# Split weights of the second MLP: kept in memory and fetched, or split anew for every chunk

**Profile.** One profiled execution on the slowest core, in us unless ns is written; L12 is line 12 of the kernel. 1 busy time (PEld: TensorE's weight loads), 2 busy tenths in 40 slices (PEclk: granted clock), 3 DMA queues, 4 the chain that ended last, 5 costly groups with the idle time before them and its releaser, 6 DMA issues.

```text
span 1009.9 us, 15142 instructions
## 1 busy us (share of the span) xinstructions
PE 993.9 (98%) x5742; PEld 920.7 (91%) x5742; DVE 667.3 (66%) x1061; ACT 466.8 (46%) x964; POOL 270.1 (27%) x264
## 2 busy tenths in 40 slices
PE   8999999989999999999999999999999999999998
PEld 7999999888999999999999999998898899889887
DVE  7888888769877644446544458788776555664453
ACT  7999999944433432114232126544443223332232
POOL 3668688964640000000000042234100100000000
PEclk9999999999999999999999999999999999999999
DMA  6555445538878585545555543766776555475432
GB/s 148 118 120 129 118 120 124 174 101 329 313 270 322 203 320 224 214 188 198 212 224 190 188 177 137 250 235 251 265 281 250 178 188 206 157 250 193 185 122 104
DMA packets 95575, 201.33 MB, mean 199 GB/s; under 512 B 62096, under 2 KB 72336, under 8 KB 82576
## 3 DMA queue, kind: packets, MB, share of 16 engines
q1 hardware_dynamic: 94448, 200.11, 57.1%
q10 hardware_dynamic: 1056, 0.26, 0.1%
HBM read 139.46 MB, written 56.17 MB: 194 GB/s over the span
## 4 chain that ended last, share of the span: by engine, by line
PE 74%; DVE 1%; issue 0%
PE ps_h L1051 40%; PE ps_y L1097 20%; PE ps_y L1078 14%; DVE Wh L1552 0%; DVE X L1756 0%; DVE kept L1520 0%; DVE y_sb L1775 0%; DVE X L1539 0%; DVE val L1539 0%
## 5 line engine op out<-in xcount | busy, mean ns | idle before, releaser
L1051 PE MATMUL ps_h<-xs_hi,Wh 128*128 128x384 f32 x1680 | 431.5, 337 | 4.2 <-DVE Wh L1552 1.3
L1051 PEld LDWEIGHTS ps_h<-xs_hi,Wh 128*128 128x128 f32 x1680 | 302.9, 188 | 28.4 <-DVE Wh L1552 2.9
L1097 PE MATMUL ps_y<-Wo,u_hi 128*128 128x512 f32 x576 | 179.1, 392 | 0.0
L1051 PE MATMUL ps_h<-xs_lo_t,Wh 128*128 128x384 f32 x480 | 161.4, 336 | 0.0
L1078 PE MATMUL ps_y<-u_hi,Wo 128*128 128x512 f32 (+1 forms) x576 | 143.8, 336 | 0.1
L1319 ACT ACTIVATE X<-X 128x768 f32<-128x768 f32 x84 | 70.8, 843 | 151.2 <-DVE X L1535 115.7
L1051 PE MATMUL ps_h<-xs_lo_b,Wh 128*128 128x384 f32 x360 | 120.8, 335 | 0.0
L1291 ACT ACTIVATE kept<-ps_h 128x384 f32<-128x384 f32 x60 | 29.1, 485 | 195.9 <-PE ps_h L1051 195.9
L1097 PEld LDWEIGHTS ps_y<-Wo,u_hi 128*128 128x128 f32 x576 | 105.8, 188 | 12.0
L1097 PE MATMUL ps_y<-Wo,u_lo 128*128 128x512 f32 x288 | 114.2, 397 | 0.0
L1078 PEld LDWEIGHTS ps_y<-u_hi,Wo 128*128 128x128 f32 x576 | 101.1, 188 | 7.2 <-issue 0.4
(11 more groups left out here) (102 smaller groups left out, 1671.0 us busy)
## 6 DMA issues: line engine op xcount, KB each, us to landing
Wh<-wh_kept SPq DMA_DIRECT2D x40, 1792.0 KB, 7.3
wh_kept<-Wh SPq DMA_DIRECT2D x19, 1792.0 KB, 9.2
Wo<-wo_kept SPq DMA_DIRECT2D x28, 1024.0 KB, 6.1
wo_kept<-Wo SPq DMA_DIRECT2D x14, 1024.0 KB, 6.7
raw<-in_moe_w_out SPq DMA_DIRECT2D x14, 512.0 KB, 4.1
o_sum<-o_both SPq DMA_DIRECT2D x32, 144.0 KB, 2.5
rcp_cols<-rcp_rows SPq DMA_DIRECT2D x32, 144.0 KB, 3.4
k_nat<-in_k SPq DMA_DIRECT2D x32, 128.0 KB, 2.6
```

The source lines that it names most:

```text
L1051: last = pe.matmul(bank(m, b), slot[:, part, w, kt, :], moving, start=first and kt == 0 and j == 0, stop=kt == 1 and j == 2, skip_group_ch ...
L1097: last = pe.matmul(ps_y[:, t * BANK:(t + 1) * BANK], u[r % 2][:, f, toks], slot[:, part, f, :], start=first_in_chunk(r) and f == 1 and j == 0,
```

**Timings so far.**

| what | value |
|---|---|
| time, median of 3 runs (range) | 1011.94 us (1009.6 to 1012.62) |
| the profiled execution: time, span | 1011.69 us, 1009.9 us |
| busy: TensorE / VectorE / ScalarE / GpSimd | 993.9 / 667.3 / 466.8 / 270.1 us |
| DMA moved | 201.33 MB, mean 199 GB/s |
| issues of split hidden weights, 1792 KB each | 40 fetches, 19 stores |
| issues of split output weights, 1024 KB each | 28 fetches, 14 stores |

**Computes.**

```python
# q, k, v: (4, 8, 576, 64); masked in blocks of 64
attn = softmax(q @ k.T / sqrt(64), mask) @ v            # -> x: 2304 tokens x 512
g = x @ w_gate                                          # (512, 1536)
y = (silu(g) * (x @ w_val)) @ w_out                     # first MLP, d_ff = 1536
h = y @ w2_in                                           # (512, 2048)
out = where(h > 0, h, exp(min(h, 0)) - 1) @ w2_out      # second MLP, d_ff = 2048
```

**Modification.** The memory for split weights holds those of the first MLP alone. All three chunks of the second MLP load the raw weights, sum and split them; none of its split weights is stored or fetched. The sequence of loads on the queue of SyncE runs to the end, with the store of each finished chunk's output among them, and VectorE subtracts the last output weights ahead of the last pair's activation.

```diff
--- before.py
+++ after.py
@@ -70,8 +70,8 @@
 
     rcp_rows = nc.dram_tensor("rcp_rows", (PAIRS, 2, S), FP32, kind="Internal").ap()
 
-    wh_kept = nc.dram_tensor("wh_kept", (2 * NP1 + NP2, P, 28 * P), FP32, kind="Internal").ap()
-    wo_kept = nc.dram_tensor("wo_kept", (NP1 + NP2, P, 4 * DM), FP32, kind="Internal").ap()
+    wh_kept = nc.dram_tensor("wh_kept", (2 * NP1, P, 28 * P), FP32, kind="Internal").ap()
+    wo_kept = nc.dram_tensor("wo_kept", (NP1, P, 4 * DM), FP32, kind="Internal").ap()
 
     ctx = ExitStack()
     with ctx:
@@ -316,28 +316,31 @@
 
 
         def splits(r):
-            return chunk_of(r) == 0
+            return chunk_of(r) == 0 or r >= PAIRS1
+
+        def keeps(r):
+            return chunk_of(r) == 0 and r < PAIRS1
 
         def pair_with(m):
             return m // 2 if m < 2 * PAIRS1 else m - PAIRS1
 
         def hidden_id(m):
-            return m % (2 * NP1) if m < 2 * PAIRS1 else 2 * NP1 + pair_of(pair_with(m))
+            return m % (2 * NP1) if m < 2 * PAIRS1 else 2 * NP1 + m - 2 * PAIRS1
 
         def out_id(r):
-            return pair_of(r) + (0 if r < PAIRS1 else NP1)
+            return pair_of(r) if r < PAIRS1 else NP1 + r - PAIRS1
 
 
 
         def kept_by(m):
 
-            return sum(slot_of(i) == slot_of(m) and splits(pair_with(i)) for i in range(m + 1)) + (slot_of(m) == 0)
+            return sum(slot_of(i) == slot_of(m) and keeps(pair_with(i)) for i in range(m + 1)) + (slot_of(m) == 0)
 
         def fetched_by(m):
             return sum(slot_of(i) == slot_of(m) and not splits(pair_with(i)) for i in range(m + 1))
 
         def out_kept_by(r):
-            return sum(i % 2 == r % 2 and splits(i) for i in range(r + 1))
+            return sum(i % 2 == r % 2 and keeps(i) for i in range(r + 1))
 
         def out_fetched_by(r):
             return sum(i % 2 == r % 2 and not splits(i) for i in range(r + 1))
@@ -560,18 +563,18 @@
             def fetch_hidden(m):
                 before = before_in_slot[m]
                 sp.wait_ge(prod_done, 7 * (before + 1))
-                if splits(pair_with(before)):
+                if keeps(pair_with(before)):
                     at_least(sp, slot_kept[slot_of(m)], 16 * kept_by(before))
-                source = m - 2 * NP1 * (pair_with(m) // NP1) if m < 2 * PAIRS1 else m - NP2 * chunk_of(pair_with(m))
+                source = m % (2 * NP1)
                 at_least(sp, slot_kept[slot_of(source)], 16 * kept_by(source))
                 sp.dma_start(Wh[slot_of(m)][:, :, :, :, :].rearrange("p a w k f -> p (a w k f)").bitcast(FP32), wh_kept[hidden_id(m)])\
                     .then_inc(slot_in[slot_of(m)], 16)
 
             def fetch_out(r):
                 sp.wait_ge(out_done, out_at(r - 2, 0, out_tiles(r - 2) - 1))
-                if splits(r - 2):
+                if keeps(r - 2):
                     at_least(sp, wo_kept_done[r % 2], 16 * out_kept_by(r - 2))
-                source = r - (NP1 if r < PAIRS1 else NP2) * chunk_of(r)
+                source = r % NP1
                 at_least(sp, wo_kept_done[source % 2], 16 * out_kept_by(source))
                 sp.dma_start(Wo[r % 2][:, :, :, :].rearrange("p a f d -> p (a f d)").bitcast(FP32), wo_kept[out_id(r)])\
                     .then_inc(wo_in[r % 2], 16)
@@ -662,17 +665,8 @@
                 fetch_out(r)
             for u in range(SPLIT1 + 3, len(units)):
                 load_unit(u)
-                keep_unit(u - 3)
-            fetch_hidden(PAIRS1 + PAIRS1 + NP2)
-            keep_unit(len(units) - 3)
-            keep_unit(len(units) - 2)
-            for r in range(PAIRS1 + NP2, FPAIRS):
-                if r + 1 < FPAIRS:
-                    fetch_hidden(PAIRS1 + r + 1)
-                if r == PAIRS1 + NP2:
-                    keep_unit(len(units) - 1)
-                fetch_out(r)
-                if pair_of(r) == 1:
+                what, r = units[u]
+                if what == "out" and r > PAIRS1 + 2 and pair_of(r) == 2:
                     store(chunk_of(r) - 1)
 
             for t in range(TT):
@@ -1255,7 +1249,7 @@
                 if what == "out":
                     if i > 1:
                         act.wait_ge(out_done, out_at(i - 2, 0, out_tiles(i - 2) - 1))
-                        if splits(i - 2):
+                        if keeps(i - 2):
                             act.wait_ge(wo_kept_done[i % 2], 16 * out_kept_by(i - 2))
                     else:
                         at_least(act, pv_done, 4 * PAIRS)
@@ -1780,6 +1774,7 @@
                 pair1(r)
             for r in range(PAIRS1, FPAIRS):
                 pair2(r)
+            out_lo(FPAIRS - 1)
             activated(FPAIRS - 1, 1)
             activated(FPAIRS - 1, 0)
             u_to_lo(FPAIRS - 1, 1)
```

**Forecast.** TensorE was taken to bound the kernel: nothing back for fetches, 0 to 0.5 us at two chunk ends plus about 0.3 at the end, so 0.3 to 0.8 on 1011.94, predicting 1012.4 us (1010.3 to 1014.6).

**Effect.** New time over old: 1.0033, so close to no change.

| | before | after |
|---|---|---|
| time, median of 20 runs (range) | 1010.21 us (1008.58 to 1013.49) | 1013.55 us (1012.56 to 1016.78) |
| span of the profiled execution | 1009.9 us | 1010.9 us |
| first to last start of an output matmul of the second MLP | 641.79 to 1006.27: 364.48 us | 639.52 to 1007.25: 367.73 us |
| DMA moved | 201.33 MB | 148.91 MB |

The ratio after to before is 1.0033, 95% interval 1.0026 to 1.0040: slower by about 3.3 us. The second MLP alone is 3.25 us longer, close to the difference of the medians (3.34).

A forecast was written before the change was run, and what follows sets the result against it.

The forecast's parts named there:

- nothing comes back for the fetches: Second MLP: fetches do not set the pace, so removing some 1.8 MB and 1 MB a pair of traffic gains nothing.
- an ordinary pair carries the splitting: Sixteen pairs of about 15.5 us: VectorE's added 3.6 us a pair fits, as in the first chunk, without TensorE stalling.
- the chunk ends: Two chunk ends, second MLP: VectorE's activation up to 0.5 us later, about TensorE's room; together 0 to 0.5 us.
- The rival: Chunk ends and copy-out pairs: GpSimd slows VectorE, TensorE waits about 2 us each, 1017 us; slower by over 0.3%: 0.11.
- The tail: Very end: subtracting the last output weights ahead of the last activation, 1.2 us, costs about 0.3 us.

**Why the prediction was near, and where it missed.**

The prediction was 1012.4 us with a range of 1010.3 to 1014.6; measured were 1013.55 us, a ratio of 1.0033 (1.0026 to 1.0040). The outcome given a chance of 0.84 was a change within 0.3%; the measured ratio lies just past that line, and its interval reaches over it on both sides. The cost over the kernel before was given as 0.3 to 0.8 us where it is 3.3. That the time came within 1.2 us is in part luck: the sum stood on 1011.94 us, the median of three runs of the kernel before, and the median of twenty is 1010.21. On that base the same sum gives 1010.5 to 1011.0 us, 2.5 to 3.0 us short.

**The cause.** Splitting the weights anew makes TensorE lose 1.40 us at each of the two chunk ends of the second MLP, because VectorE comes out of the chunk end 1.54 us late, and 0.46 us at the very end. VectorE is that late because GpSimd's sums run beside its added subtractions: with those sums cut to a few columns it was 0.30 us late and the two pairs lost 0.15 us each. With VectorE's subtractions for the next hidden weights cut to a few columns at those two ends alone, the kernel took 1010.98 us, 1.0004 of before, and the second MLP 2.80 us less than after the change. With the last output weights split earlier as well it took 1010.37 us, 0.9994 of before, with no wait of TensorE in the second MLP.

**Right: nothing comes back for the fetches.** The prediction said that TensorE sets the pace with or without fetches. 52 MB of traffic less, the DMA's busy share down from 0.69 to 0.21 in the stretch from 680 to 705 us, and TensorE still starts 126 matmuls in 25 us. The Trainium skill, page SBUF — State Buffer, section Who interferes with whom, says that a DMA never contends with a compute engine; by that rule, too, the removed traffic is worth nothing to TensorE, and the trace agrees with its pairs of 15.69 us in both kernels.

**Right: an ordinary pair carries the splitting.** It said that VectorE's 3.6 us more a pair fit into the room of an ordinary pair. All ordinary pairs last 15.69 us, also those that copy out a finished chunk, where VectorE has three copies more. They do so even where GpSimd slows the splitting: at 846.61 us of the kernel after two low parts took 2.06 us beside the sums, and the pair still lasted 15.69 us. At its last block, at 851.01 us, VectorE waits for TensorE again, for 0.65 us.

**Right in place, wrong in size: the chunk ends.** It put the cost of both together at 0 to 0.5 us, from an estimate that VectorE's activation would end up to 0.5 us later and that TensorE had about that much room. Measured were 1.54 us of lateness, 0.22 us of room and 2.79 us of cost. The step that failed is this term of the sum: it took the subtractions at their undisturbed length (two of 0.55 us, which end to end take 1.03). At the chunk end GpSimd makes the sums for the pair after next just then; VectorE's two low parts took 1.71 us in place of 1.03, and the low part of x beside them 1.49 us in place of 0.95. With those sums cut to a few columns and VectorE's work whole, VectorE was 0.30 us late and the pairs lost 0.15 us in place of 1.40. Without GpSimd the estimate of the lateness would have held; its estimate of the room was too large also then. The room could have been read from the kernel before: ScalarE's copy ended 0.37 us before the product that needs it began, and a product that waits for the copy begins 0.15 us after its end, which leaves 0.22 us.

**The rival was the mechanism.** The prediction named as the strongest way to slower that GpSimd's sums slow VectorE, about 2 us at each chunk end and at each pair that copies out, 1017 us. It happened at the two chunk ends, at 1.40 us each, and not at the copying pairs; ScalarE was not the one that was late. That GpSimd can slow VectorE could have been read in the kernel before, from the two operations of the activation: they had means of 1229 and 1097 ns in the first chunk, where the weights are summed, against 958 and 755 ns from 770 to 970 us, where they are fetched and only the sums of the activations are left for GpSimd. The two subtractions in question did not show it: their mean of 550 ns over the first chunk is the undisturbed one, as no sum ran beside them there; but one subtraction of the summed weights, at 708.73 us, did meet a sum and took 1.51 us in place of 1.22. The slowdown was used for the rival and left out of the sum.

**The tail.** About 0.3 us were forecast from VectorE's 1.2 us operation ahead of the last activation; 0.46 us were measured, and moving that operation alone gave 0.46 us back. The low part and TensorE both came when forecast, if one allows for the last pair lying 0.52 us later in this trace than in that of the kernel before. TensorE could have come to it at 998.85 us (the last tile before it starts its last matmul at 998.62 and takes 0.23 to the next start) and started at 999.20: 0.35 us, of which 0.18 show as idle; the first two matmuls after the wait also took 0.70 us where two take 0.62.

**Not ScalarE.** The profile puts the wait at the chunk ends down to a copy of ScalarE. With ScalarE's three roundings cut to a few columns there (one run), the pairs still took 17.06 and 17.08 us: ScalarE waited for VectorE, and the time that VectorE gained by an earlier rounding (0.34 us) was lost to a longer overlap with GpSimd (2.13 us for the two low parts).

**What to carry to other kernels.**

In this kernel one engine sets the pace, and work given to its helpers cost nothing in the ordinary pairs and something at the places where the helper's own load peaks. In such a case add up the helper's work pair by pair, and at the fullest one in order of time. Take its operations at the length that they have while the engine beside them runs, not at their mean, and compare the delay with the room of the wait that ends last, here 0.22 us. A wait that the profile puts down to one engine is followed back a step when that engine was idle itself until another let it go.

**What was not expected of the hardware.**

GpSimd slows some operations of VectorE and not others. Subtractions with both operands in SBUF took 1.71 and 2.13 us for two beside GpSimd's sums and 1.03 without; an addition of the same kind with one operand in PSUM took 0.54 to 0.56 us beside them and without them, as at 734.92 us of the kernel after, where a sum runs from 734.55 to 735.40 us. But one operand is not enough to be safe: the first operation of the activation has a single operand, in SBUF, and took 1.84 us beside GpSimd and 0.56 us without. VectorE, kernel before, with GpSimd at work at the first line and idle at the second, and GpSimd beside the first:

```profile
679.79 1.84 DVE L1761 TENSOR_SCALAR X<-X 128x768 f32<-128x768 f32 x1
...
744.27 0.56 DVE L1761 TENSOR_SCALAR X<-X 128x768 f32<-128x768 f32 x1
```

```profile
679.36 1.86 POOL L772 TENSOR_TENSOR x_sum<-X,x_sum 128x768 f32<-128x768 f32 x1 [8.98 <-PE ps_h L1051]
```

The Trainium skill, page SBUF — State Buffer, section Who interferes with whom, states that a VectorE instruction with two SBUF inputs contends with a GpSimd instruction that reads SBUF, and that one with at most one SBUF input does not, unless it runs in a 2-port performance mode, which a tensor_scalar can enter. The trace agrees with the first two in the subtractions and the additions; the slowed tensor_scalar fits the exception, but the trace does not show the mode. It is mutual: GpSimd's third sum took 1.20 us at the chunk end, and 0.74 us in the kernel in which VectorE's low parts were cut there. How the delay is shared between the two engines was not tested.

An earlier start can cost what it saves: in the kernel with the short roundings the two low parts began without a wait, ran longer beside the sums, and ended with the same delay of TensorE (1.14 against 1.15 us).
